# Upper levels of a scan's score matrix: even and odd heads to different groups of output partitions

## The chip, the cores and the metric
One core of a Trainium2 chip runs the whole program in one launch. The metric is device time in microseconds (us), the median of several runs. Engines are named PE (TensorE), DVE (VectorE), ACT (ScalarE), POOL (GpSimd) and SP (SyncE, which issues loads).

## The reference, cut to what matters
Three stages follow each other: an attention with a decaying complex state, a gated feed-forward layer, and a mixture of eight experts with one expert per token. The change lies in the first. Batch 4, 8 heads, 768 positions, head dimension 48:

```python
mag = np.sqrt(a_re * a_re + a_im * a_im)
scale = np.minimum(mag, 0.999) / (mag + 1e-06)
a_re_n, a_im_n = (a_re * scale, a_im * scale)
for t in range(S):
    ar, ai = (a_re_n[:, :, t, :, None], a_im_n[:, :, t, :, None])
    new_re = ar * S_re - ai * S_im
    new_im = ar * S_im + ai * S_re
    kv = np.einsum('bhd,bhe->bhde', k[:, :, t], v[:, :, t])
    S_re, S_im = (new_re + kv, new_im)
    y[:, :, t] = np.einsum('bhd,bhde->bhe', q[:, :, t], S_re)
```

The rows of y then go through `silu(xn @ w_gate) * (xn @ w_val) @ w_out` (3072 tokens, 384 wide, 1536 inner), and each token through the two matrices of its expert.

## The kernel before, in words
**Chunks and pairs.** The 24 chunks of 128 positions are taken in 12 pairs; the two chunks of a pair are u = 0 and u = 1. Within a chunk the state is not carried from position to position. The kernel builds for each head the matrix A of decayed scores between positions (128 x 128, lower positions as keys, upper ones as queries), multiplies it with the values, and adds the product of the queries with the state that enters the chunk.

**Levels.** A is built by doubling. At level ell, with L = 2^ell, positions fall into blocks of 2L; the scores between keys of a block's first half and queries of its second half are one matmul per block and head (L1061, L1067), on QT and KT: queries and keys turned so that the 96 numbers (real and imaginary part) of a head lie on partitions. After the level's matmuls DVE multiplies the decays of the halves into QT and KT (L678, L680) and into the products of decays PP (L687), so that the next level's matmuls can use the same arrays. There are 7 levels.

- Levels 0 to 4 (L below 32): each matmul takes 32 keys and 16 queries, in four blocks j, and writes 32 output partitions at 32j. DVE copies what belongs to the level into a compact array `diagonal` (L682), and ACT later copies that into A (step `blocks`, L888).
- Levels 5 and 6 (L = 32, 64), the upper levels: at level 5 each head has two matmuls, from 32 keys at positions 0 or 64 and 32 queries, and they write output partitions 0 to 31 and 64 to 95. At level 6 each head has one, 64 keys and 64 queries, to output partitions 0 to 63. The results of head h lie at columns 64h and on of pG[u], one PSUM tile per chunk (the profile calls chunk 0's tile pL, chunk 1's pG). ACT copies them straight into A (L879): two copies of 32 partitions by 8 heads by 32 at level 5, one of 64 by 8 by 64 at level 6.

**What waits for what.** `g_ready[u]` counts levels that PE finished, `q_level` and `k_level` the multiplies of DVE, `a_high[u]` ACT's copies into A. Per pair and chunk a_high rises by A_COPIES: four of `blocks`, two of level 5, one of level 6. PE waits on it ahead of level 6 (L1055: blocks and level 5 copied, since level 6 writes over the same PSUM), ahead of the outputs (L1085) and the products of keys and values (L1108), and ahead of the next pair's level 0 (L1052: all). POOL waits on it in the step `own` (L496), because ACT's source `diagonal` lies in the tile that POOL then writes.

**Order of the work.** Each engine walks the same list of steps, written out by hand (STEPS), and takes those it has a part in. The steps of a pair's levels stand between those of other stages: `gate`, `silu`, `hid` are the feed-forward layer of the pair before (PE L1135 to L1137, ACT L941, DVE L724), `out` its second matmul (PE L1151), `logits` the routing (PE L1200). Around the change a later pair has level 4, `phase`, `blocks`, gate 10, level 5, logits, gate 11, level 6, `own`, two parts of `out`, `turn_back` (KT turned to positions on partitions, PE L1080, copied by ACT L816), and the outputs (PE L1097 with A, L1100 with the state). The first two pairs have other lists, in which the splitting of the feed-forward weights (PE L1003, L1004; ACT L921, L927) takes the place of the gates. After the last pair the feed-forward layer drains, the routing is finished, and the experts run.

Of the kernel before, what the change touches and what calls it, by code (L numbers as in the profile page):

```python
# [30 lines left out]
ACT = mybir.ActivationFunctionType  # L31
# [3 lines left out]
B, H, S, D = 4, 8, 768, 48  # L35
# [10 lines left out]
HALF = CH // 2  # L46
HH = H // 2
# [17 lines left out]
ONE = 1  # L65
# [9 lines left out]
BLOCK = SEPARATE  # L75
NBLOCK = CH // BLOCK
ODD = BLOCK // 2
UPPER_COPIES = 2
A_COPIES = UPPER_COPIES + NBLOCK + 1

LISTED = 4
N_HOT, N_DIFF = 10, 11
# [103 lines left out]
def build(nc, q, k, v, a_re, a_im, w_gate, w_val, w_out, rms_g, emb, tau, w1, w2, out, xd):  # L186
# [11 lines left out]
    with top:  # L198
# [57 lines left out]
        with a:  # L256
# [22 lines left out]
            A = [raw_tiles[0][:, u * H * CH:(u + 1) * H * CH].rearrange("p (h t) -> p h t", h=H) for u in range(U)]  # L279
# [27 lines left out]
            pG = [pL, ps(a, "pG1", [P, 512])]  # L307
# [30 lines left out]
            g_ready, a_copied, a_high = per_slot("g_ready"), per_slot("a_copied"), per_slot("a_high")  # L338
# [28 lines left out]
            with nc.Block() as block:  # L367
# [69 lines left out]
                def _(pool):  # L437
                    g = nc.gpsimd
# [27 lines left out]
                    for ell in range(LOW):  # L466
                        L, nb = 1 << ell, HALF >> ell
# [8 lines left out]
                    def body(i, stages):  # L476
                        np_ = (i + 1) * U
                        n0 = i * U
                        for stage, step, x in steps_of(i):
                            if stage not in stages:  # L480
                                continue
                            if step == "sums":
                                u = x
# [8 lines left out]
                            elif step == "own":  # L492
                                u = x
                                if "lev" in stages:

                                    pool.wait_ge(a_high[u], (i + 1) * A_COPIES - 1 + ONE)  # L496
                                if "fin" in stages:

                                    pool.wait_ge(p_level[U - 1], (i + 1) * LEVELS)
                                pool.wait_ge(qk_loaded[u], (i + 2) * 32)  # L500

                                pool.wait_ge(sm["tp_ready"], i * TA + TA + turns_until(u))
                                g.tensor_tensor(qk[u][:, :, :], q_t[u][:, :, :], k_t[u][:, :, :], ALU.mult).then_inc(sm["qk_ready"], 1)  # L503
                                pool.wait_ge(sm["qk_ready"], np_ + u + 1)
                                pool.wait_ge(sm["r_ready"], np_ + u + 1)
                                g.tensor_tensor(q_t[u][:, :, :], q_t[u][:, :, :], r_[u][:, :, :], ALU.mult).then_inc(sm["qr_ready"], 1)
                            elif step == "tables":
                                g.memset(ones, 1.0).then_inc(tables_ready, 1)
                                g.iota(count[:, :], [[1, P]], base=0, channel_multiplier=0, allow_small_or_imprecise_dtypes=True).then_inc(tables_ready, 1)
                                g.iota(weight8[:, :], [[-1, NE]], base=NE, channel_multiplier=0, allow_small_or_imprecise_dtypes=True).then_inc(tables_ready, 1)  # L510
                                g.iota(token[:, :], [[P, NU]], base=-NTOK, channel_multiplier=1, allow_small_or_imprecise_dtypes=True).then_inc(tables_ready, 1)
                            elif step == "quotients":
                                u = x
                                pool.wait_ge(sm["rd_ready"], np_ + u + 1)
                                pool.wait_ge(sm["ima_ready"], np_ + u + 1)
                                g.tensor_tensor(tt[u][:, :, :], rd[u][:, :, :], ima[u][:, :, :], ALU.mult).then_inc(sm["t_ready"], 1)
                                pool.wait_ge(sm["rmd_ready"], np_ + u + 1)

                                pool.wait_ge(sm["tp_ready"], i * TA + TA + 2 * u + 2)
                                g.tensor_tensor(r_[u][:, :, :], rd[u][:, :, :], rmd[u][:, :, :], ALU.mult).then_inc(sm["r_ready"], 1)  # L520
                            elif step == "rotate" and i > 0:
                                u = x
                                pool.wait_ge(sm["sc_ready"], np_ + u + 1 + CREDIT)
                                pool.wait_ge(sm["diag_ready"], np_ + u + 1)
                                pool.wait_ge(sm["qr_ready"], np_ + u + 1)

                                pool.wait_ge(sm["tp_ready"], i * TA + TA + turns_until(u))
                                for dst, src in ((qcs, q_t), (kcs, k_t)):
                                    ins = g.tensor_tensor(dst[u][:, :, :, :], cs[u][:, :, :, :],
                                                          src[u][:, :, None, :].to_broadcast([P, H, 2, D]), ALU.mult)  # L530
                                    if dst is qcs:
                                        ins.then_inc(sm["q_rotated"], 1)
                                        pool.wait_ge(sm["q_rotated"], np_ + u + 1)
                                ins.then_inc(sm["kcs_ready"], 1)
# [262 lines left out]
                def _(act):  # L797
                    s = nc.scalar
# [19 lines left out]
                    def body(i, stages):  # L818
                        np_, n0 = (i + 1) * U, i * U
                        m, e = i - 1, i - 2  # L820
                        for stage, step, x in steps_of(i):
                            if stage not in stages:
                                continue
                            if (stage, step) == ("lev", "turn"):

                                u, part = turned(x)
# [7 lines left out]
                            elif step == "squares":  # L834
                                u = x
# [6 lines left out]
                            elif step == "abs":  # L842
                                u = x
# [28 lines left out]
                            elif step == "level" and x >= LOW:  # L872
                                L = 1 << x
                                for u in range(U):
                                    act.wait_ge(a_copied[u], (i + 1) * LOW + ONE)
                                    act.wait_ge(g_ready[u], i * LEVELS + x + 1)
                                    for n in range(HALF // L):
                                        at_ = n * 2 * L
                                        s.activation(A[u][at_:at_ + L, :, at_ + L:at_ + 2 * L],  # L879
                                                     pG[u][at_:at_ + L, :].rearrange("p (h t) -> p h t", h=H)[:, :, n * L:(n + 1) * L],  # L880
                                                     ACT.Copy).then_inc(a_high[u], 1)
                            elif step == "blocks":
                                act.wait_ge(sm["a_cleared"], U)
                                for u in range(U):
# [13 lines left out]
                            elif step == "double":  # L898
                                u = x
                                act.wait_ge(sm["r_ready"], np_ + u + 1)  # L900
                                s.activation(rr[u][:, :, 1, :], r_[u][:, :, :], ACT.Copy).then_inc(sm["rr_ready"], 1)
                            elif step == "sines":
                                u = x
# [13 lines left out]
                            elif step == "high":  # L917
                                n, kk = divmod(x, KC)
# [4 lines left out]
                            elif step == "low":  # L923
                                n, kk = divmod(x, KC)
# [3 lines left out]
                            elif step == "output" and x % 2:  # L928
                                u = x // 2
# [54 lines left out]
                def _(pe):  # L984
                    mm = nc.tensor
                    pe.wait_ge(consts, n_first)
                    def body(i, stages):
                        np_, n0 = (i + 1) * U, i * U
                        m, e = i - 1, i - 2
                        for stage, step, x in steps_of(i):  # L990
# [49 lines left out]
                            elif step == "level":  # L1040
                                ell, L = x, 1 << x
                                for u in range(U):
                                    if ell == 0:

                                        pe.wait_ge(sm["evac_done"], i * TA + CREDIT + turns_until(u))
                                    if ell:
                                        pe.wait_ge(q_level[u], i * LEVELS + ell + ONE)
                                        pe.wait_ge(k_level[u], i * LEVELS + ell + ONE)

                                    pe.wait_ge(a_copied[u], i * LOW + min(ell, LOW) + ONE)  # L1050
                                    if ell == 0:
                                        pe.wait_ge(a_high[u], i * A_COPIES + ONE)  # L1052
                                        pe.wait_ge(sm["state_ready"], n0 + u + ONE)
                                    elif ell == LEVELS - 1:
                                        pe.wait_ge(a_high[u], i * A_COPIES + NBLOCK + UPPER_COPIES + ONE)  # L1055
                                    for h in range(H):
                                        if L >= SEPARATE:

                                            for n in range(HALF // L):
                                                at = n * 2 * L  # L1060
                                                ins = mm.matmul(pG[u][at:at + L, h * HALF + n * L:h * HALF + (n + 1) * L],  # L1061
                                                                KT[u][:, h, at:at + L], QT[u][:, h, at + L:at + 2 * L],
                                                                start=True, stop=True)
                                            continue
                                        for j in range(NBLOCK):
                                            at = slice(j * BLOCK, (j + 1) * BLOCK)
                                            ins = mm.matmul(pG[u][at, h * ODD:(h + 1) * ODD], KT[u][:, h, at],  # L1067
                                                            QT[u][:, h, at].rearrange("p (n two l) -> p n two l", two=2, l=L)[:, :, 1, :],
                                                            start=True, stop=True)
                                    ins.then_inc(g_ready[u], 1)  # L1070
# [561 lines left out]
```

## Time and profile before

| | before |
|---|---|
| median of 3 runs | 1235.38 us (1233.74 to 1237.87) |
| span of the profiled execution | 1232.7 us (no other time is shown for it; the median lies 2.7 us above the span) |
| PE busy | 1155.6 us, 94% |
| DVE busy | 814.1 us, 66% |
| ACT busy | 619.9 us, 50% |
| POOL busy | 348.5 us, 28% |
| instructions | 46295, of them 19931 matmul records |

The busy time of PE counts stretches in which at least one record runs. Records overlap: the duration printed for one is from its start to its modelled end, and the rate at which PE works is the distance between starts. In a timeline a row that stands for many instructions shows the start of the first and the time to the end of the last. Times in a timeline or a window are us from the start of the span. PEclk and the granted clock are shares of TensorE's full clock.

### The profile page before, as it was taken

The numbers are of one execution on the slowest core, as the hardware profiler recorded it, in microseconds if no ns is written. First come the engines' busy times: TensorE is split into PE (matmuls) and PEld (weight loads), VectorE is DVE, ScalarE is ACT, GpSimd is POOL, SyncE is SP. The second block draws the span as 40 slices with busy tenths as digits, with TensorE's granted clock in tenths as the row PEclk, the third lists the DMA queues.
The fourth block names the chain that finished last, engine by engine and source line by source line (L and its number), as shares of the span: only waits on it lengthen the run. The fifth ranks groups of instructions, "written<-read, shape, count | busy, mean of one in ns | idle before, by whom it ended". The sixth has DMA issues, their size and how long they took to land. (4 is left out here: it accounts for less than half of the span.)

```text
span 1232.7 us, 46295 instructions
## 1 busy us (share of the span) xinstructions
PE 1155.6 (94%) x19931; PEld 1008.4 (82%) x19931; DVE 814.1 (66%) x1631; ACT 619.9 (50%) x1324; POOL 348.5 (28%) x342
## 2 busy tenths in 40 slices
PE   1778899999999999999999999999998999999996
PEld 0447779888797979788797979888877999999996
DVE  5796967777776767777776767635366455545553
ACT  4757365563747365564746465453434333433442
POOL 7140333331606043331605133300002222232222
PEclk9988899999999999999999999999998999999999
DMA  6222321020303021020302020000306533343411
GB/s 167 64 68 41 105 47 35 22 60 3 79 4 77 6 48 35 22 61 3 79 4 62 20 47 9 10 22 4 117 12 203 182 124 98 119 143 132 138 39 31
DMA packets 157141, 78.34 MB, mean 64 GB/s; under 512 B 131020, under 2 KB 144876, under 8 KB 156961
## 3 DMA queue, kind: packets, MB, share of 16 engines
q1 hardware_dynamic: 148560, 59.04, 18.3%
q0 software_dynamic: 4384, 11.88, 3.2%
q10 hardware_dynamic: 4016, 4.73, 1.2%
q8 instruction: 148, 2.42, 0.8%
q14 instruction: 33, 0.26, 0.1%
HBM read 66.15 MB, written 11.06 MB: 63 GB/s over the span
## 5 line engine op out<-in xcount | busy, mean ns | idle before, releaser
L1151 PE MATMUL pO<-wo_sb,hid 128*128 128x384 f32 x576 | 205.3, 495 | 0.2 <-ACT x L946 0.2
L941 ACT ACTIVATE silu<-pGV 128x256 f32<-128x256 f32 x144 | 55.0, 383 | 218.3 <-PE pGV L1137 217.8
L1151 PEld LDWEIGHTS pO<-wo_sb,hid 128*128 128x128 f32 x576 | 102.3, 190 | 56.0 <-issue 0.3
L1135 PE MATMUL pGV<-xT_hi,wg_hi 128*128 128x256 f32 x432 | 133.7, 310 | 0.5 <-DVE hid L724 0.4
L1485 ACT ACTIVATE h_hi<-pH 128x256 fp32r<-128x256 f32 x128 | 49.1, 384 | 165.1 <-PE pH L1430 165.1
L724 DVE TENSOR_TENSOR hid<-silu,pGV 128x256 f32<-128x256 f32 x144 | 59.4, 414 | 100.9 <-ACT silu L941 100.5
L503 POOL TENSOR_TENSOR qcs<-qin,kin 128x384 f32<-128x384 f32 x24 | 24.5, 1021 | 355.3 <-issue 334.3
L1136 PE MATMUL pGV<-xT_lo,wg_hi 128*128 128x256 f32 x432 | 121.0, 280 | 0.0
L1137 PE MATMUL pGV<-xT_hi,wg_lo 128*128 128x256 f32 x432 | 121.0, 280 | 0.0
L1135 PE MATMUL pGV<-xT_hi,wv_hi 128*128 128x256 f32 x432 | 120.9, 280 | 0.0
L1137 PE MATMUL pGV<-xT_hi,wv_lo 128*128 128x256 f32 x432 | 120.9, 280 | 0.0
L1136 PE MATMUL pGV<-xT_lo,wv_hi 128*128 128x256 f32 x432 | 120.9, 280 | 0.0
L1599 DVE SCALAR_TENSOR_TENSOR h_lo<-pH,h_hi 128x256 fp32r<-128x256 f32 x128 | 54.3, 425 | 85.9 <-ACT h_hi L1485 85.9
L678 DVE TENSOR_TENSOR QT<-QT,PP 96x512 f32<-96x512 f32 x144 | 101.6, 706 | 5.7 <-PE pL L1061 4.6
L680 DVE TENSOR_TENSOR KT<-KT,PP 96x512 f32<-96x512 f32 x144 | 103.7, 720 | 0.0
L1135 PEld LDWEIGHTS pGV<-xT_hi,wg_hi 128*128 128x128 f32 x432 | 81.7, 189 | 5.6 <-DVE xT_lo L716 0.8
L1136 PEld LDWEIGHTS pGV<-xT_lo,wg_hi 128*128 128x128 f32 x432 | 81.8, 189 | 2.8
L1137 PEld LDWEIGHTS pGV<-xT_hi,wg_lo 128*128 128x128 f32 x432 | 81.6, 189 | 0.0
L1137 PEld LDWEIGHTS pGV<-xT_hi,wv_lo 128*128 128x128 f32 x432 | 81.5, 189 | 0.0
L1136 PEld LDWEIGHTS pGV<-xT_lo,wv_hi 128*128 128x128 f32 x432 | 81.5, 189 | 0.0
L1135 PEld LDWEIGHTS pGV<-xT_hi,wv_hi 128*128 128x128 f32 x432 | 81.4, 189 | 0.0
L1308 POOL DMA_INDIRECT out_dram<-yb,index_out x32 | 32.1, 1004 | 141.0 <-DVE yb L1594 128.5
(309 smaller groups left out, 3208.0 us busy)
## 6 DMA issues: line engine op xcount, KB each, us to landing
raw<-in_moe_w SPq DMA_DIRECT2D x20, 768.0 KB, 6.4
w_sb<-in_moe_w SPq DMA_DIRECT2D x16, 768.0 KB, 9.7
re<-in_a_re SPq DMA_DIRECT2D x24, 192.0 KB, 2.8
im<-in_a_im SPq DMA_DIRECT2D x24, 192.0 KB, 3.4
qin<-in_q SPq DMA_DIRECT2D x24, 192.0 KB, 2.9
kin<-in_k SPq DMA_DIRECT2D x24, 192.0 KB, 3.6
vin<-in_v SPq DMA_DIRECT2D x24, 192.0 KB, 3.6
routed_rows<-x ACTq DMA_DIRECT2D x24, 192.0 KB, 2.4
```

Of the source, the lines that this page charges most:

```text
L503: g.tensor_tensor(qk[u][:, :, :], q_t[u][:, :, :], k_t[u][:, :, :], ALU.mult).then_inc(sm["qk_ready"], 1)
L678: w.tensor_tensor(qr, qr, pv[:, :, 0:1].to_broadcast([D2, H * nb, L]), ALU.mult).then_inc(q_level[u], 1)
L680: w.tensor_tensor(kl, kl, pv[:, :, 1:2].to_broadcast([D2, H * nb, L]), ALU.mult).then_inc(k_level[u], 1)
L724: w.tensor_tensor(hid[:, f, :], act_g[f % 2], pGV[f % 2][:, TOKS:2 * TOKS], ALU.mult).then_inc(sm["h_ready"], 1)
L941: s.activation(act_g[f % 2], pGV[f % 2][:, 0:TOKS], ACT.Silu).then_inc(sm["act_ready"], 1)
L1135: mm.matmul(to, hi, x_hi[:, kk, :], start=(kk == 0), stop=False)
L1136: mm.matmul(to, hi, x_lo[:, kk, :], start=False, stop=False)
L1137: ins = mm.matmul(to, lo, x_hi[:, kk, :], start=False, stop=(kk == KC - 1))
L1151: ins = mm.matmul(pO[:, 0:HD], hid[:, f, s_ * P:(s_ + 1) * P], wo_sb[:, f, :], start=(f == 0), stop=(f == NF - 1))
L1308: g.indirect_dma_start(out, bass.IndirectOffsetOnAxis(ap=index_out[u][:, s_:s_ + 1].bitcast(U32), axis=0), yb[u][:, s_, :], None, bounds_c ...
L1485: s.activation(h_hi[:, f, :], pH[f % 3][:, 0:ROWS], ACT.Relu).then_inc(sm["h_hi_ready"], 1)
L1599: w.scalar_tensor_tensor(out=h_lo[:, f, :], in0=pH[f % 3][:, 0:ROWS], scalar=0.0, in1=h_hi[:, f, :].bitcast(F32), op0=ALU.max, op1=ALU.sub ...
```

## The change
Heads are written by their parity. At both upper levels an even head's scores go to the partitions that they went to before, an odd head's to the L partitions above them. So level 5 writes all four groups of 32 output partitions, one after the other, and level 6 both groups of 64. A head's columns are now at L times h // 2. ACT makes one copy per group: at level 5 four of 32 partitions by 4 heads by 32 instead of two by 8 heads, at level 6 two of 64 by 4 heads by 64 instead of one. A copy of odd heads reads partitions L above those of A that it writes. The constants and one wait follow: UPPER_COPIES is 4 and the copies of level 6 are TOP_COPIES = 2. The matmuls are as many as before, of the same shapes, in the same order.

```diff
-UPPER_COPIES = 2
-A_COPIES = UPPER_COPIES + NBLOCK + 1
+UPPER_COPIES = 4
+TOP_COPIES = 2
+A_COPIES = UPPER_COPIES + NBLOCK + TOP_COPIES
...
-                                    pool.wait_ge(a_high[u], (i + 1) * A_COPIES - 1 + ONE)
+                                    pool.wait_ge(a_high[u], (i + 1) * A_COPIES - TOP_COPIES + ONE)
...
                                     for n in range(HALF // L):
                                         at_ = n * 2 * L
-                                        s.activation(A[u][at_:at_ + L, :, at_ + L:at_ + 2 * L],
-                                                     pG[u][at_:at_ + L, :].rearrange("p (h t) -> p h t", h=H)[:, :, n * L:(n + 1) * L],
-                                                     ACT.Copy).then_inc(a_high[u], 1)
+                                        for odd in range(2):
+                                            by_two = A[u][at_:at_ + L, :, at_ + L:at_ + 2 * L].rearrange("p (g two) t -> p g two t", two=2)
+                                            s.activation(by_two[:, :, odd, :],
+                                                         pG[u][at_ + odd * L:at_ + (odd + 1) * L, 0:HH * L].rearrange("p (g t) -> p g t", g=HH),
+                                                         ACT.Copy).then_inc(a_high[u], 1)
...
                                             for n in range(HALF // L):
                                                 at = n * 2 * L
-                                                ins = mm.matmul(pG[u][at:at + L, h * HALF + n * L:h * HALF + (n + 1) * L],
+                                                to = at + h % 2 * L
+                                                ins = mm.matmul(pG[u][to:to + L, h // 2 * L:(h // 2 + 1) * L],
                                                                 KT[u][:, h, at:at + L], QT[u][:, h, at + L:at + 2 * L],
                                                                 start=True, stop=True)
```

## Rows read from the trace of the kernel before

**Rows 1.** The page's busy time, share of the span and instructions of each engine.
```profile
PE 1155.6 (94%) x19931; PEld 1008.4 (82%) x19931; DVE 814.1 (66%) x1631; ACT 619.9 (50%) x1324; POOL 348.5 (28%) x342
```

**Rows 2.** Windows of 40 us: length, busy us of each engine, clock, DMA.
```profile
80.00:120.00 40.00, 32.77 (x766) 26.17 (x765) 26.81 (x52) 30.11 (x61) 4.72 (x4) 0.87 0.16 32
...
560.00:600.00 40.00, 38.24 (x908) 30.86 (x907) 27.40 (x58) 20.22 (x47) 11.71 (x8) 1.00 0.17 37
```

**Rows 3.** Waits of PE: line, waited for, us in total, times, longest.
```profile
PE pM L1037 <- DVE scratch L642: 26.2, 2, 24.0
PE pG L1067 <- issue: 5.2, 6, 1.7
...
PE pL L1061 <- ACT raw L879: 0.8, 1, 0.8
```

**Rows 4.** Timeline of a pair's levels 5 and 6: start, length, engine, line.
```profile
573.78 0.70 PE L1061 MATMUL pL<-QT,KT 96*32 96x32 f32 x32
574.31 0.64 PE L1061 MATMUL pG<-QT,KT 96*32 96x32 f32 x29
...
574.81 0.59 PE L1200 MATMUL pO<-enT,rows 128*32 128x8 f32 x46
...
575.16 0.76 ACT L879 ACTIVATE raw<-pL 32x256 f32<-32x256 f32 x2
...
575.94 0.78 ACT L879 ACTIVATE raw<-pG 32x256 f32<-32x256 f32 x2
576.43 0.68 DVE L680 TENSOR_TENSOR KT<-KT,PP 96x512 f32<-96x512 f32 x1
...
577.57 1.15 PE L1061 MATMUL pL<-QT,KT 96*64 96x64 f32 x16
578.18 0.42 DVE L724 TENSOR_TENSOR hid<-silu,pGV 128x256 f32<-128x256 f32 x1 [0.56 <-ACT silu L941]
578.55 1.10 PE L1061 MATMUL pG<-QT,KT 96*64 96x64 f32 x16
578.76 0.69 DVE L678 TENSOR_TENSOR QT<-QT,PP 96x512 f32<-96x512 f32 x1 [0.16 <-PE pL L1061]
...
579.58 2.85 PE L1151 MATMUL pO<-wo_sb,hid 128*128 128x384 f32 x8
...
582.27 0.82 PE L1080 MATMUL pT<-ident,KT 96*128 96x96 f32 x8
```

**Rows 5.** Groups by line and shape: count, busy us and mean ns, idle before.
```profile
L1061 PE MATMUL pL<-QT,KT 96*64 96x64 f32 x192 | 13.7, 225 | 0.8 <-ACT raw L879 0.8
```

**Rows 6.** Timeline of level 4 of the same pair.
```profile
561.93 0.74 PE L1067 MATMUL pL<-QT,KT 96*32 96x16 f32 x64
562.53 0.73 PE L1067 MATMUL pG<-QT,KT 96*32 96x16 f32 x64
```

**Rows 7.** Timeline of the outputs of the same pair.
```profile
585.11 0.27 PE L1100 MATMUL pM<-state,QT 96*32 96x48 f32 x8
...
585.20 0.27 PE L1097 MATMUL pM<-vin,raw 128*32 128x48 f32 x8
```

**Rows 8.** Timeline of level 6 in the first pair.
```profile
82.56 0.77 ACT L879 ACTIVATE raw<-pL 32x256 f32<-32x256 f32 x2
...
83.48 1.12 PE L1061 MATMUL pL<-QT,KT 96*64 96x64 f32 x16 [0.75 <-ACT raw L879]
```

**Rows 9.** Groups by line and shape on ACT.
```profile
L879 ACT ACTIVATE raw<-pL 32x256 f32<-32x256 f32 x24 | 8.8, 368 | 0.3
...
L879 ACT ACTIVATE raw<-pL 64x512 f32<-64x512 f32 x12 | 7.1, 590 | 7.3 <-PE pL L1061 7.3
...
L855 ACT ACTIVATE raw<-x 32x80 f32<-32x80 f32 x4 | 1.1, 262 | 0.1
...
L856 ACT ACTIVATE raw<-ident 32x32 f32<-32x32 f32 x4 | 0.8, 211 | 0.0
```

**Rows 10.** Timeline of the weight loads (PEld) of level 6 in another pair.
```profile
300.69 1.01 PEld L1061 LDWEIGHTS pL<-QT,KT 96*64 96x64 f32 x16
```

## The prediction
> **What bounds the kernel now.** I read the busy shares first, then the stretches of 40 us, then the list of what TensorE (PE) waited for, then the timeline of one pair of chunks. The busy shares put PE at 94% of the span, ScalarE (ACT) at 50%, VectorE at 66% [rows 1]. The stretches say where the remaining 6% lies: mostly in the first 160 us. In the stretch shown of a later pair PE is busy 38 of 40 us, at a granted clock of 1.00 (the level of 2.4 GHz); from 80 to 120 it is busy 33 of 40 us at a mean of 0.87, so for some of it at the lower level [rows 2]. The list of waits agrees: the longest entry is 24 us at the start; other engines hold PE up by a few us in total, and for the line this change edits, L1061, there is one wait, 0.8 us, on L879 [rows 3]. So from the second pair on, the end of the attention phase is set by how fast PE gets through its program, and a us taken out of PE there should come out of the total.
>
> **What the change takes from PE.** The timeline of one pair [rows 4] shows the upper levels of both chunks (pL is chunk 0, pG chunk 1). Level 5 runs 573.78 to 574.81: 1.03 us for 64 records, and pL's 32 go from 573.78 to 574.31, 16.6 ns from one to the next. (A level-5 step has 8 heads x 2 = 16 matmuls in the code, so each is two records.) Level 6 runs 577.57 to 579.58: 2.01 us for 32 records, 61 to 64 ns each. The durations printed are 0.2 us per record because the records overlap; only the distances between starts count. The form recurs in all 12 pairs: 192 records of level 6 in pL are 12 x 16 [rows 5].
>
> Why is a record 61 ns at level 6 and 16.6 at level 5? Levels below write four groups of 32 output partitions in turn, level 5 two groups (0-31, 64-95), level 6 only one (0-63). At level 4, four groups of 16 columns, 64 records take 0.60 us, 9.4 ns each [rows 6]. In the outputs, four groups of 48 columns, 8 records take 0.09 us, 11 ns each [rows 7]. The plain price of a column is in the eight wide matmuls behind level 6: 579.58 to 582.27 is 336 ns for 384 columns, 0.875 ns a column [rows 4]. So 48 columns should take 42 ns; at 11 ns a record four of them (44 ns) run side by side. 32 columns should take 28 ns; level 5's two take 33. 64 columns should take 56 ns; level 6's one takes 61. In each case a round over the groups costs one stream plus 2 to 5 ns.
>
> After the change level 5 writes four groups and level 6 two; the counts of matmuls, and their shapes, stay.
> - Level 5: one round of four is 28 + 5 = 33 ns by that reading, 8 ns a record; but level 4, with shorter streams, does not get under 9.4. I take 9.4 to 11, middle 10.2: 64 x 10.2 = 0.65 us instead of 1.03, **0.38 us saved** a pair. The ends are 0 (no record goes faster than now) and a stream shared by four, 28 / 4 = 7 ns a record: 1.03 - 64 x 0.007 = 0.58 us.
> - Level 6: no row shows two groups of 64. Level 5 is nearest: two groups at one stream plus 5. That gives 61 ns a round, at level 5's ratio (33 / 28) 66; 30.5 to 33 ns a record, I take 32: 32 x 32 = 1.02 us instead of 2.01, **0.98 us saved** a pair. The ends are 0 (the groups do not overlap) and 2.01 - 32 x 28 = 1.11 us.
> - Together 1.36 us a pair.
>
> The first pair I leave out: there PE waits for the copies of level 5 (it starts level 6 at 83.48, after 0.75 us of idleness, the copies having begun at 82.56 [rows 8]); four copies end some 0.3 us later than two, which uses up what the shorter level 6 gives. 11 x 1.36 = **15.0 us**.
>
> **What it adds.** On ACT, level 5 goes from two copies of 32x256 to four of 32x128, level 6 from one of 64x512 to two of 64x256. 32x256 takes 368 ns, 64x512 590, 32x80 262, 32x32 211 [rows 9]. A 32x128 is bounded by 262 and 368; on the line through 256 and 512 it is 257, between 80 and 256 it is 291; I take 280. Level 5 then costs 4 x 0.28 = 1.12 us instead of the 0.76 to 0.78 of its two copies, level 6 2 x 0.37 = 0.74 instead of 0.59: +0.50 a chunk, +1.0 us a pair, 12 us in all. It lies beside PE's work, and the cover is this [rows 4]: the copies start at 575.16, so chunk 0's end at 576.28 and chunk 1's at 577.40. PE needs them for its level 6, at 577.57 - 0.38 = 577.19 and half a us later at 577.70. Margins are 0.9 and 0.3 us. Were each copy as dear as before (0.38 from start to start), chunk 1's would end at 578.2 and PE would wait 0.5 us a pair, 5.5 us in all: that sets the high end. Behind a waiting level 6 on PE stand the `out` matmuls, the turn-back and the outputs, that is everything.
>
> PE also waits at level 6 for VectorE's multiplies of level 5; chunk 1's last starts at 576.43 and takes 0.68, so it is done by 577.11 [rows 4]: 0.6 us of margin. Behind level 6, VectorE has the product `hid` in hand from 578.18 and begins chunk 0 of level 6 at 578.76; it can begin some 0.5 us sooner. PE's turn-back, at 582.27 now and at 580.9 then, needs the two multiplies, about 1.4 us from 578.2: 579.6, still ahead. GpSimd's `own` waits for a count of copies that keeps its sense (level 5 copied); from the third pair on the code has it wait for VectorE's last product of level 6 as well, which comes later and now a little sooner. No DMA and no queue is moved.
>
> PE's waits called "issue" (for example 6 of 1.7 us at most in L1067 [rows 3]) sit where many small records follow each other; shorter levels can deepen one that falls just behind them. I allow 0 to 3 us.
>
> **Where the skill speaks against it.** The levels below show 9.4 ns from start to start [rows 6]. The Trainium skill's page "TensorE: Matmul & The Clock Gate" ("Wait — 56ns, not 53.3ns?") says that the distance between starts never falls below about 25 ns. This trace does not agree; by that rule level 5, at 16.6, would have nothing left to gain, and the sum would be 11 x 0.98 = 10.8 us, 1224.6.
> The weight loads of level 6 follow each other as the matmuls do, 16 in 1.01 us, 63 ns each [rows 10], so this trace cannot tell by level 6 alone whether the stream or the load sets its pace. The same page, "Part 3: Packing small matmuls — row/col tiling", says that a weight load overlaps running matmuls only where the row group differs; here all matmuls use the same 96 rows. That is the second rival below.
>
> **The sum.** The profiled span is 1232.7; the median of the runs is 1235.4, 2.7 more, which I carry along unchanged. 1232.7 - 15.0 = 1217.7; with 2.7, **1220.4 us**.
>
> **Rivals.**
> 1. *Only level 6 gains.* Level 5 has reached a floor of the record at 16.6. Against it: 9.4 at level 4 and 11 in the outputs, with weights of the same 32 columns. 1235.4 - 10.8 = 1224.6. Chance 0.08.
> 2. *Only level 5 gains.* Level 6's 61 ns is its weight load, and loads into two groups go one after the other. For: 63 ns a load, the same rows for both groups. Against: loads of 32 columns pass at 9.4 ns each, so one of 64 should need no more than some 20. 11 x 0.38 = 4.2: 1231.2. Chance 0.08.
> 3. *The gain is absorbed.* Something runs level with PE in each pair (VectorE's chain of levels, ACT's order of copies and silus) and the gain turns into a wait before the turn-back or the outputs. Against: the margins of 0.3 to 1.4 us above, and PE's short list of waits. 1233 to 1236. Chance 0.04.
> 4. *Slower: the copies across partitions.* Odd heads are now read from partitions 32 (or 64) above where they are written, and no row of this trace shows such a copy. If each shifted one of level 5 took 1.0 us instead of 0.28, the four in a pair would end 2.9 us later, at 580.3 instead of 577.4; PE would wait 2.6 us at 577.7 and lose 2.6 - 1.36 = 1.2 us a pair, 13.6 us: 1249. It decides from about 0.7 us a copy (4 x 0.42 = 1.7 us eats the 0.3 of margin and the 1.36). For it nothing but the missing row. Chance 0.05.
>
> **How the numbers follow.** The forecast has the remaining 0.75. Its own spread: 17.5 us if level 5 and 6 both reach 9.4 and 31 ns and the first pair counts too, 9.5 if the copies are as dear as before: 1218 to 1226; with the runs' own spread of 2 us and rival 1 inside, the range is 1216 to 1227, which leaves rivals 2, 3 and 4 (0.17) out. 0.3% is 3.7 us, about what a measurement of this kernel can tell from none. Faster by more: forecast, rival 1 and half of rival 2, 0.87; within: the rest of rival 2 and rival 3, 0.08; slower: 0.05.
>
> **What would show it.** In the trace after, a pair's level 5 in about 0.65 us and its level 6 in about 1.0 us, L1061's records and shapes as many as now; L879 with 144 copies instead of 72, near 0.28 and 0.37 us; PE's list without a wait of level 6 on L879 beyond the first pair; busy shares of ACT up by about 12 us. I am wrong if level 6 stays at 60 ns a record (rival 2), if the levels shrink but the distance between pairs does not (rival 3), or if L879's copies with shifted partitions show a duration of their own (rival 4).

## The result, and the profile after

The changed kernel takes 1228.16 us (1226.23 to 1229.34, 4 runs) where the kernel before takes 1236.12: 8.0 us less, a ratio of 0.9939 with a 95% interval of 0.9920 to 0.9957. A second comparison with 12 runs, told below, gives 0.9952 (0.9934 to 0.9970), 5.9 us. Here and below a time is a median; the ratio is worked out from the single runs and need not be that of two medians (the medians of the second comparison are 4.9 us apart). The forecast was 15.0 us less; the sign was right, the size about half, and the time lies above the range.

The page's first part after (compare [rows 1]):

```profile
PE 1143.3 (93%) x19931; PEld 992.2 (81%) x19931; DVE 817.3 (67%) x1631; ACT 632.3 (52%) x1396; POOL 350.1 (29%) x342
```

PE is busy 12.3 us less with as many records, ACT 12.4 us more. The timeline of levels 5 and 6 of the pair that [rows 4] show (line 1061 is now 1065, 879 is 882, 1151 is 1155, 1112 is 1116, 1200 is 1204):

```profile
568.40 0.46 PE L1065 MATMUL pL<-QT,KT 96*32 96x32 f32 x32
568.67 0.47 PE L1065 MATMUL pG<-QT,KT 96*32 96x32 f32 x31
...
568.98 0.61 PE L1204 MATMUL pO<-enT,rows 128*32 128x8 f32 x47
...
569.86 1.13 ACT L882 ACTIVATE raw<-pL 32x128 f32<-32x128 f32 x4
...
571.01 1.15 ACT L882 ACTIVATE raw<-pG 32x128 f32<-32x128 f32 x4
...
571.84 0.69 PE L1065 MATMUL pL<-QT,KT 96*64 96x64 f32 x16
...
572.36 0.64 PE L1065 MATMUL pG<-QT,KT 96*64 96x64 f32 x16
...
572.92 0.59 PE L1155 MATMUL pO<-wo_sb,hid 128*128 128x384 f32 x1
```

Level 5 takes 0.58 us (568.40 to 568.98) instead of 1.03, level 6 1.08 us (571.84 to 572.92) instead of 2.01. So 1.38 us a pair are gone, in each of the ten middle pairs: 13.8 us. In the first pair the two levels take 0.1 us less and in the last 0.4, because level 6 waits there for ACT; that makes 14.3 us. The forecast had 1.36 a pair and 15.0. In the pair shown, ACT's four copies end at 570.99 and 572.16, ahead of the level 6 that waits for them. What was taken out of PE is there; about half of it did not come out of the total.

The waits of PE, by the same view as [rows 3] (line 1067 is now 1071, 1100 is 1104; "issue" is time in which PE waited for nothing that the profile shows):

```profile
PE pG L1071 <- issue: 7.9, 8, 2.9
PE pG L1116 <- issue: 7.7, 6, 2.4
...
PE pM L1104 <- issue: 3.0, 2, 1.5
...
PE pL L1065 <- ACT raw L882: 1.7, 2, 1.4
...
PE pG L1065 <- ACT raw L882: 1.0, 2, 0.5
```

and one row of before, of the line that is now 1116:

```profile
PE pG L1112 <- issue: 5.0, 4, 1.7
```

All rows called issue together have grown from 17.6 to 23.8 us; level 6's waits for ACT from 0.8 to 2.7 us, in the first and the last pair alone. Now the stretch in which PE sets the pace, as one window (length, busy us of PE, PEld, DVE, ACT, POOL, then clock). Before:

```profile
160.00:880.00 720.00, 708.55 (x15293) 599.25 (x15293) 505.43 (x977) 392.87 (x839) 211.13 (x170) 1.00 0.16 37
```

After:

```profile
160.00:880.00 720.00, 703.70 (x15333) 592.58 (x15332) 509.04 (x979) 405.85 (x907) 213.59 (x171) 1.00 0.17 37
```

PE stands idle 720 - 703.70 = 16.3 us of it, before 11.5: 4.9 us came back as idleness. The longest wait in it stands in chunk 1's products of the same pair:

```profile
586.73 0.60 PE L1116 MATMUL pG<-vin,raw 128*32 128x48 f32 x30
589.72 0.48 PE L1116 MATMUL pG<-vin,raw 128*32 128x48 f32 x17 [2.39 <-issue]
590.13 4.14 PE L1155 MATMUL pO<-wo_sb,hid 128*128 128x384 f32 x7
```

In the trace of before the same 17 records have waited too:

```profile
593.42 0.60 PE L1112 MATMUL pG<-vin,raw 128*32 128x48 f32 x30
595.61 0.45 PE L1112 MATMUL pG<-vin,raw 128*32 128x48 f32 x17 [1.58 <-issue]
```

The wait has grown from 1.58 to 2.39 us, and the wide matmuls behind it are slow: 7 in 4.14 us, where 8 took 2.85 [rows 4]. The windows of the changed kernel at the two such places say why:

```profile
450.20:453.40 3.20, 3.20 (x63) 2.48 (x55) 2.26 (x6) 2.81 (x6) 0.00 (x0) 0.50 0.98 191
590.10:593.40 3.30, 3.30 (x10) 1.83 (x6) 1.07 (x4) 0.47 (x2) 0.00 (x0) 0.50 0.99 192
```

The granted clock is 0.50 (1.2 GHz) for 3.4 us from about the end of a wait, where before had no such stretch between 160 and 880 us. Each costs, by estimate, half its length, 1.7 us: the eight wide matmuls behind the wait take 4.30 us from start to start (590.13 to 594.43) instead of 2.69 [rows 4], 1.6 more.

The sum can be made in the two profiles themselves. From level 6 of the second pair to level 6 of the twelfth there are ten pairs, before and after:

```profile
157.98:853.00 695.02, 683.60 (x14855) 582.14 (x14854) 499.94 (x963) 382.59 (x817) 213.07 (x172) 1.00 0.16 34
158.07:847.45 689.38, 674.03 (x14855) 570.80 (x14855) 503.13 (x964) 391.94 (x875) 215.44 (x173) 1.00 0.16 34
```

The changed kernel is 5.6 us shorter there, and 5.2 over its whole span (1227.5 for 1232.7; this execution was the slowest of the four). Of the 13.8 us, 15.35 - 11.42 = 3.93 came back as idleness and 2 x 1.7 at the lower clock: 6.5 should be left. The account closes to 0.9 us; in the second profile of the changed kernel, by the same sum, to 1.4.

**What PE waits for there.** The DMA packets inside the 2.39 us (queue, kind, then packets, MB, and their time as a share of 16 engines; the queue of kind "instruction" has its own row):

```profile
q10 hardware_dynamic: 34, 0.04, 11.2%
q8 instruction: 1, 0.02, 5.6%
q1 hardware_dynamic: 28, 0.00, 2.4%
```

This is the window 587.45 to 588.50; from 583.20 to 587.45 and from 588.50 to 589.72 queue q8 has no packet. Four such places (near 246, 450, 522 and 590 us) recur in eight of the profiles, and each of the 32 waits there ends 1.2 to 1.5 us after one 16 KB packet of q8 has landed. PE takes two instructions per record, a matmul and a load of its weights. It is not the rate of the queue that holds PE up, since q8 stood still for 4.3 us ahead of this packet, but how late a packet starts. By an estimate from the 13 profiles (12 packets for the 1510 records between the waits near 522 and 590 us, 126 records a packet) a packet starts between 160 and 880 us at most some 147 records ahead of the first record that needs it, at the median some 90, at the least none. It takes about 1 us, and PE goes on 1.2 to 1.5 us later. Ninety wide matmuls of 0.34 us [rows 4] cover that many times over; ninety products at some 17 ns (48 from 595.59 to 596.40 in a run below), 1.5 us, do not.

### The profile page after: what moved, and what is told of

It is laid out like the page before. It is cut to its first block and busy times, and to the rows that moved or that the text cites. A ratio compares the mean times of both kernels' runs of the same rounds, so it can differ in the third digit from the quotient of the medians.

```text
span 1227.5 us, 46367 instructions
## 1 busy us (share of the span) xinstructions
PE 1143.3 (93%) x19931; PEld 992.2 (81%) x19931; DVE 817.3 (67%) x1631; ACT 632.3 (52%) x1396; POOL 350.1 (29%) x342
## 5 line engine op out<-in xcount | busy, mean ns | idle before, releaser
L1155 PE MATMUL pO<-wo_sb,hid 128*128 128x384 f32 x576 | 207.8, 499 | 0.2 <-ACT x L949 0.2
```

The costliest lines, as they stand in the source:

```text
L1155: ins = mm.matmul(pO[:, 0:HD], hid[:, f, s_ * P:(s_ + 1) * P], wo_sb[:, f, :], start=(f == 0), stop=(f == NF - 1))
```

## The experiments

The kernel before ran again in each set; times and ratios are against those runs. Theory 1: the missing half is given back where PE waits for its instructions, and in the stretches at the lower clock that follow. Theory 2, the rival: ACT's additional copies hold PE up.

**The change once more** (no edit).

> The changed kernel once more, for a second profile and a tighter ratio. Both theories: 6 to 10 us faster than before. Theory 1 (given back): the two upper levels are 1.4 us a pair shorter, 15 us in eleven pairs, and the missing half is lost between the pairs, in PE's waits called issue and in stretches at the lower clock; which of them and how long changes from run to run, so this profile shows other losses than the first one, but again some 20 us or more of issue waits on PE (17.6 in the profile before, from the rows of PE's waits) and one or more stretches at the lower clock between 160 and 880 us. Theory 2 (copies): ScalarE's additional copies hold PE up, so the losses stand at level 6 and behind it, at the same places as in the first profile.

1229.1 us against 1234.0, ratio 0.9952 (0.9934 to 0.9970). This profile is idle for 14.6 us of the 720, 3.1 more than before, and again has two stretches at 0.50, at 451 and now at 523 instead of 590 us. The stretches moved between executions, while level 6's waits for the copies hardly changed, 2.6 us for 2.7. The sum of PE's issue waits was 19.9 us, about the 20 expected.

**The copies alone.**

```diff
-                                                to = at + h % 2 * L
-                                                ins = mm.matmul(pG[u][to:to + L, h // 2 * L:(h // 2 + 1) * L],
+                                                ins = mm.matmul(pG[u][at:at + L, h * HALF + n * L:h * HALF + (n + 1) * L],
...
-    pG[u][at_ + odd * L:at_ + (odd + 1) * L, 0:HH * L].rearrange("p (g t) -> p g t", g=HH),
+    pG[u][at_:at_ + L, :].rearrange("p (g two t) -> p g two t", two=2, t=HALF)[:, :, odd, n * L:(n + 1) * L],
```

> The matmuls as before (level 5 to two groups, level 6 to one), but ScalarE copies even and odd heads apart, as many copies of the same sizes as in the change, without a shift of partitions. It shows what ScalarE's additional 12 us cost by themselves. Theory 1: hidden, within 2 us of before. Theory 2: they stand on the path, 5 to 8 us slower than before, which is the part of the forecast that is missing.

1234.5 against 1234.0, ratio 1.0005 (0.9994 to 1.0015). Twice the copies cost nothing that can be measured when PE does not get shorter. Where it does get shorter, the list of waits above puts down 1.9 us more to them, at the two ends; in the ten middle pairs no level 6 waits for them. Theory 2 falls as the cause of the missing half. The groups of copies, in this kernel without a shift of partitions:

```profile
L882 ACT ACTIVATE raw<-pL 32x128 f32<-32x128 f32 x48 | 10.1, 257 | 0.3
L882 ACT ACTIVATE raw<-pL 64x256 f32<-64x256 f32 x24 | 7.7, 372 | 7.0 <-PE pL L1064 7.0
```

and in the changed kernel, where half of them are shifted:

```profile
L882 ACT ACTIVATE raw<-pL 32x128 f32<-32x128 f32 x48 | 12.7, 265 | 0.9
...
L882 ACT ACTIVATE raw<-pL 64x256 f32<-64x256 f32 x24 | 9.1, 378 | 2.0 <-PE pL L1065 1.3
```

8 and 6 ns more on the mean: copies across partitions are not dear. (The sources also lie at other columns in the two kernels.)

**Each level alone.** The condition is on the level, for matmuls and copies alike; the counts follow. This is the kernel with level 6 alone; the other has `ell == LOW`.

```diff
...
+                                                split = ell == LEVELS - 1
+                                                to = at + h % 2 * L if split else at
+                                                col = h // 2 * L if split else h * HALF + n * L
...
```

> Level 6 as changed, level 5 as before (two groups, two copies of 8 heads). Level 6 takes 1.08 us instead of 2.01 in a pair, 0.93 x 11 = 10.2 us. Theory 1: part of it is given back at the issue waits, 4 to 10 us faster. Theory 2: the half-size copies of level 5 are gone, so nearly all of it stays: 9 to 11 us faster, as much as the whole change or more.

> Level 5 as changed, level 6 as before (one group, one copy). Level 5 takes 0.58 us instead of 1.03 in a pair, 0.45 x 11 = 5 us. Theory 1: 0 to 5 us faster, the sum with the run of level 6 alone need not be that of the whole change. Theory 2: four copies instead of two ahead of level 6 cost more than the 0.45 us: within 1 us of before or slower.

Level 6 alone: 1231.3, ratio 0.9974 (0.9958 to 0.9990), 3.2 us of 10.2. Level 5 alone: 1231.3, 0.9975 (0.9963 to 0.9987), 3.1 us of 5. Theory 2 falls here too: it had 9 to 11 us for level 6 and at most 1 for level 5. Theory 1's 0 to 5 us held for level 5; its 4 us at least for level 6 are just missed. The profile of level 5 alone is of an execution 3 us faster than its median; in the ten pairs it is 4.6 us shorter than before for 4.5 taken out, so where the missing 2 us of the median went is open. The profile of level 6 alone has three stretches at the lower clock at places named above:

```profile
245.60:248.90 3.30, 3.30 (x6) 1.78 (x6) 1.11 (x4) 0.57 (x2) 0.00 (x0) 0.50 0.81 162
522.10:525.40 3.30, 3.30 (x32) 2.02 (x24) 1.03 (x4) 0.50 (x2) 0.00 (x0) 0.50 0.82 162
593.80:597.10 3.30, 3.30 (x6) 1.79 (x7) 0.97 (x4) 0.43 (x2) 0.00 (x0) 0.50 0.75 149
```

With level 5 alone, as with the copies alone and before, there is none. In the trace the packet that ends the wait starts 0.8 to 2.0 us ahead of the wait in those three kernels (12 waits); in the three with a shortened level 6 it starts within 0.3 us of the wait's begin in 8 of 12. With level 6 shortened PE mostly comes to these places as the packet only starts. The loads of queries and keys fill the DMA engines then (0.8 to 1.1 of them in the 2 us ahead of the packet, in those 8), which suggested holding the loads back; but in the 12 waits of the other three kernels the engines are as full (0.7 to 1.0).

**Loads held back**, in the changed kernel and in the one before:

```diff
                             sp.wait_ge(sm["kcs_ready"], i * U + u + 1)
+                            if i >= 3:
+                                sp.wait_ge(sm["kv_ready"], i * U)
                             load(i, u, q_t, q, qk_loaded)
```

> The changed kernel, but SyncE holds the loads of queries and keys back until the products of the pair that runs are done (one more wait on kv_ready); nothing else moves, and they are needed some 60 us later. Theory 1, now sharper: the gain is lost where PE stands in issue waits inside the outputs and products of four pairs (at 246, 450, 522, 590 us), for a block of its own instructions that comes behind these loads on the DMA engines, and in the stretches at the lower clock that follow. Then these four waits fall from 1.5 to 2.4 us to under 1 us each, no stretch at the lower clock is left between 160 and 880 us, and the kernel is 4 to 9 us faster than the changed one: 11 to 16 us under before, near the forecast of 15. Rival (the loads have nothing to do with it, the waits come from PE's own pace): as the changed kernel, 5 to 8 us under before, with the same waits.

> The kernel before with the same held-back loads, as the control. Theory 1: its four waits of 1.3 to 1.7 us shrink too, but no stretch at the lower clock is to be had back: 1 to 4 us faster than before, so that the distance to the changed kernel with held-back loads is 9 to 14 us, nearer to 15 than the 6 to 8 measured without. Rival: as before.

1225.4 against 1235.5, ratio 0.9916 (0.9894 to 0.9939), and 1232.7, ratio 0.9974 (0.9962 to 0.9987). Holding them back is worth some 3 us, but to both kernels: the distance is 7.3 us, not the 9 to 14 expected. The waits did not all fall under 1 us (1.2, 1.5, 2.4, 1.2), and one stretch at 0.50 stayed, at 518.7. So the loads are not the cause of the waits; that part of the expectation was wrong. Nor do the profiles show that they lengthen them: the four waits add up to 6.3 us with the loads held back, and to 6.3 and 8.4 in the two profiles of the changed kernel; in the control the idle time from 160 to 880 us is 11.2 us, before 11.5. Where the 3 us come from stays open.

**Wide matmuls between the small ones**, in two of the lists of steps:

```diff
-    ("lev", "output", 2), ("lev", "output", 3), ("lev", "products", 1), ... ("lev", "state", 1),
-    ("finA", "out", 6), ("finA", "out", 7),
+    ("lev", "output", 2), ("finA", "out", 6), ("lev", "output", 3), ("finA", "out", 7), ("lev", "products", 1), ... ("lev", "state", 1),
```

> The changed kernel with two steps of the output layer put between the small matmuls: out 6 between the outputs of chunk 1, out 7 ahead of its products, 2.7 us of wide matmuls that stood behind them. Theory 1: PE takes its instructions more slowly there, the block arrives in time, the waits shrink below 1 us and the lower clock is not seen: 4 to 9 us faster than the changed kernel. Rival: as the changed kernel, or slower by up to 3 us where the state and the next pair wait for the later outputs.

> The kernel before with the same two steps put between, as the control. Theory 1: 2 to 5 us faster than before (waits of 1.3 to 1.7 us four times). Rival: as before, or slower by up to 3 us.

1221.1 against 1235.5, ratio 0.9883 (0.9860 to 0.9905), and 1232.1, ratio 0.9971 (0.9958 to 0.9984). The remedy gives 3.4 us to the kernel before and about 8 to the changed one (from another set of runs), and the change is now worth 11.0 us. One wait of 1.1 us is left, near 448 us. The timeline of the same pair, changed kernel with the steps between:

```profile
584.87 1.56 PE L1153 MATMUL pO<-wo_sb,hid 128*128 128x384 f32 x4
586.36 0.88 PE L1114 MATMUL pG<-vin,raw 128*32 128x48 f32 x48
```

The products run through, 48 in one piece. The window of 160 to 880 us in this kernel:

```profile
160.00:880.00 720.00, 712.32 (x15445) 597.05 (x15445) 512.92 (x994) 405.36 (x909) 212.82 (x171) 1.00 0.16 37
```

and in the control:

```profile
160.00:880.00 720.00, 715.72 (x15328) 601.60 (x15327) 504.34 (x976) 393.59 (x845) 211.08 (x170) 1.00 0.16 37
```

No stretch at the lower clock in either; idle 7.7 against 4.3 us. Some 14 us out of PE less 3.4 is near the measured 11.0. In both kernels the losses fall by more than the time, by 7.2 us for 3.4 and by 8.6 + 3.4 = 12 for about 8: the moved steps make PE busy for some 4 us more, which no run takes apart.

**The borders of the blocks**, the stretches of PE's program that one packet each brings. 16 small matmuls ahead of PE's program:

```diff
                     pe.wait_ge(consts, n_first)
+                    for _ in range(16):
+                        mm.matmul(pT[0][:, 0:16], ident[:, :], ident[:, 0:16], start=True, stop=True)
```

> The changed kernel with 16 small matmuls (32 records, 64 instructions with their weight loads) ahead of PE's program, into a PSUM tile that is written again later, at a time when PE waits for the first inputs anyway. It shifts every later instruction by 64 places. Theory 1 (the long issue waits stand at the borders of blocks of PE's own instructions): the waits stay at the same number in PE's list of records and so fall 32 records earlier in the work: of chunk 1's products, where the long wait near 590 us now stands ahead of the last 17 records, 49 come after it, that is the whole product and the end of the outputs. The median moves by a few us in either direction. Rival (they belong to the work at that place: PSUM, semaphores, the array): the waits stay ahead of the same 17 records.

> The kernel before with the same 64 instructions ahead, as the control of the size: theory 1, the wait near 595 us moves 32 records earlier there too; the median moves by a few us in either direction, and the distance between the two shifted kernels may be any from 4 to 14 us, since it depends on where the borders fall. Rival: everything as before, within 1 us.

In the changed kernel the wait of that pair now stands here:

```profile
595.46 0.20 PE L1106 MATMUL pM<-state,QT 96*32 96x48 f32 x1 [0.59 <-issue]
595.59 0.88 PE L1118 MATMUL pG<-vin,raw 128*32 128x48 f32 x48
```

1 + 48 = 49 records follow it, 32 more than the 17 of before: it kept its number in PE's program (11518 records lie ahead of it with and without the shift), not its place in the work, and in the control likewise. The rival falls. The times hardly moved: 1230.1 against 1235.1, ratio 0.9958 (0.9939 to 0.9976), and 1236.3, ratio 1.0011 (0.9999 to 1.0023). Other pairs have long waits now: seven of 1 us or more between 160 and 880 us in either shifted kernel, where the two without the shift have four. The changed one has three stretches at 0.50 (at 246, 318 and 526 us). The control now has one stretch at 0.50 as well, at 669.3, behind a wait of 2.2 us: a shortened level 6 isn't needed for it, a long wait is what they share.

**Both remedies.**

> The changed kernel with both remedies, the output layer's steps 6 and 7 between the small matmuls and the loads of queries and keys held back. Theory 1: the wait of 1.1 us that is left in the run with the steps between (near 448 us, behind loads) shrinks, 0 to 3 us faster than that run: 14 to 17 us under before. Rival (the loads cost nothing once the steps lie between): the same as that run, 14 us under before.

1219.4 against 1235.1, ratio 0.9870 (0.9851 to 0.9889), 16 us under before and the fastest version run. The wait near 448 us is gone. Against the run with the steps alone it is 1.7 us, within the intervals of both.

## Why the prediction was wrong

- **What a pair loses on PE: right.** 1.36 us forecast, 1.38 measured (level 5 0.58 for 0.65, level 6 1.08 for 1.02). Records are 8.4 ns apart at level 5 (32 from 568.40 to 568.67) and 32 to 35 ns at level 6, so groups of output partitions do overlap, the groups of 64 too. Rivals 1 and 2 fall. The rule of the Trainium skill, page "TensorE: Matmul & The Clock Gate" ("Wait — 56ns, not 53.3ns?"), of about 25 ns at least from start to start, does not hold here. Nor does what the same page of the Trainium skill says in "Part 3: Packing small matmuls — row/col tiling", that a load overlaps running matmuls only where the row group differs: all matmuls here use the same 96 rows, and a load and a matmul come every 32 to 35 ns, less than the 56 ns of one stream by the 0.875 ns a column of [rows 4]. The reading that "in each case" a round costs one stream plus 2 to 5 ns held for level 5 (34 for 28), but not for level 4, where four records of 16 columns take 38 ns for a stream of 14.
- **ACT's copies: right in the main**, 265 to 269 and 378 ns for 280 and 370, hidden in the middle pairs; rival 4 falls. The margin of 0.3 us I took from one pair, and I counted the last pair with the middle ones. There level 6 waits 0.30 and 0.48 us for the copies, and the pair gives 0.4 us instead of 1.36:

```profile
847.33 1.15 ACT L882 ACTIVATE raw<-pG 32x128 f32<-32x128 f32 x4
847.45 0.69 PE L1065 MATMUL pL<-QT,KT 96*64 96x64 f32 x16 [0.30 <-ACT raw L882]
...
848.62 0.85 PE L1065 MATMUL pG<-QT,KT 96*64 96x64 f32 x16 [0.48 <-ACT raw L882]
```

- **The failed step is the first one:** "a us taken out of PE there should come out of the total". PE's list of waits named few other engines, and I read the waits called issue as a remainder, "0 to 3 us". They are a second limit on PE, the arrival of its instructions, which holds PE up where small records follow each other. Idleness rose by 4.9 and 3.1 us in two profiles, not by 0 to 3; and the 0 to 3 that I allowed entered neither the sum of 15.0 nor the range.
- **A missing term:** the clock. I counted on 1.00 after 160 us because before shows it there. Its waits of 1.3 to 1.7 us passed without a fall in that profile; longer ones, up to 2.7 us, were often followed by 3.4 us at 0.50, and two or three of these cost, by the estimate above, 3 to 5 us. Not each long wait is followed by one (2.27 us near 247 us in the second profile of the change was not), and one of 1.5 us was, so the length of the wait alone does not decide; what else does I did not settle.
- **Rival 3** (the gain absorbed) is what half happened, but at a place 15 us behind the levels and by no engine it named.
- **Open:** what decides how many records ahead a packet starts, why the shortening of level 6 costs more than that of level 5, and why holding the loads back gives some 3 us in either kernel.

## What to carry to other kernels

Where an engine is busy 98% of a stretch, its remaining waits still decide what a shortening there is worth: read each "issue" wait, look whether a packet of the instruction queue lands just ahead of its end, and count with it taking part of what you save. Where small matmuls follow each other in hundreds, try wide ones between them; here moving two steps gave the change 11 us instead of 6 to 8. Matmuls that write 32 or 64 output partitions should visit all groups of output partitions in turn: here that took level 5 from 16.6 to 8.4 ns a record and level 6 from 61 to 64 ns to 32 to 35.

## What the runs showed of the hardware that I had not expected

- PE's instructions arrive in 16 KB packets of a DMA queue of their own (148 in the launch); PE goes on 1.2 to 1.5 us after such a packet has landed (32 waits), and between 160 and 880 us it waits for them up to 2.7 us, in stretches of small matmuls.
- In the steady stretch the granted clock fell to 0.50 for 3.4 us at such waits (from 0.6 us ahead of a wait's end to 0.7 us behind it), though PE had run at 1.00 for hundreds of us.
- ACT copies from PSUM to other partitions of SBUF at about the price of a copy to the same ones: 265 ns on the mean for 32x128 where half of the copies are shifted, 257 where none is.
